# Token mixes formed from PSUM and a ScalarE-scaled shift, with the square kept in PSUM

## The edit

`xT` goes. `qT` gets a zero column in front, and an attention product has 289 columns, token n-1 of the half's first token ahead of it. ScalarE writes the product, shifted by a token, times 1 - mu into `prev` (once for each of the two mixes), and VectorE forms each mix in one instruction from the product in PSUM, mu and `prev`; the second one frees the bank. `kmix` and `rmix` hold both halves, and all mixes of the next batch are made in steps 4 to 7 of the second half, with one attention product before and one behind each down-projection of steps 3 to 6. VectorE's square is written back to its PSUM bank, `sq_lo` follows at once and reads it there, and ScalarE makes `sq_hi` itself with Square from its relu; an up-projection waits for `sq_lo` of two steps earlier instead of for the square. In batch 0 the products of the second half stand behind the first half's gates, and the order of the weight splits on VectorE is changed. Buffers that lay over the early staging area are moved so that they no longer do.

The core of the diff (declarations of buffers and semaphores left out):

```diff
@@ -400,16 +407,10 @@
             wait_full(e, u)
             if t == 0 and not (isinstance(b, int) and b == 0):
                 wait_full(e, att_use(b - 1, "xT", 7))
-            copy(e, qT[:, :, t:S:NT], misc(u)[:, 0:NC * TOK].rearrange("p (c n) -> p c n", c=NC)).then_inc(misc_free[u[0]], 1)
-
-    def attended(e, b, h, cs):
-        for c in cs:
-            u = att_use(b, "xT", NC * h + c)
-            wait_full(e, u)
-            if h == 0 and c == 0:
-                after(e, kmix_ready, 2 * b)
-                after(e, rmix_ready, 2 * b)
-            copy(e, xT[:, c, 1 + h * HALF:1 + (h + 1) * HALF], misc(u)[:, 0:HALF]).then_inc(misc_free[u[0]], 1)
+            copy(e, qT[:, :, 1 + t:S + 1:NT], misc(u)[:, 0:NC * TOK].rearrange("p (c n) -> p c n", c=NC)).then_inc(misc_free[u[0]], 1)
+
+    def mixed(e, b, h):
+        wait_read(e, att_use(b, "xT", NC * h + NC - 1))
 
...
@@ -664,7 +665,7 @@
             for c in cs:
                 u = att_use(b, "xT", NC * h + c)
                 wait_free(pe, u)
-                pe.matmul(misc(u)[:, 0:HALF], kvn[:, c], qT[:, c, h * HALF:(h + 1) * HALF],
+                pe.matmul(misc(u)[:, 0:HALF + 1], kvn[:, c], qT[:, c, h * HALF:(h + 1) * HALF + 1],
                           start=True, stop=True).then_inc(misc_full[u[0]], 1)
 
...
+            if isinstance(b, int) and b == 0 and h == 0:
+                attend(0, 1, range(NC))
             pe.wait_ge(xk_hi_done, m + 1)
             pe.wait_ge(xk_lo_done, m + 1)
             if isinstance(b, int) and b == 0 and h == 0:
                 chunks_ready(pe, K_READY)
 
             def up(f):
-                after(pe, sq_ready, NF * m + (f - 1))
+                after(pe, sq_lo_done, NF * m + (f - 1))
...
                 if beside and h == 1:
                     if f in (1, 2):
                         q_turn(b + 1, range(3 * f - 3, 3 * f - 1))
-                    if f in (3, 4):
-                        attend(b + 1, f - 3, range(0, 2))
+                    if 3 <= f < 7:
+                        attend(b + 1, (f - 3) // 2, range((f - 3) % 2 * 2, (f - 3) % 2 * 2 + 1))
                 down(f)
                 if beside and h == 1:
                     if f in (1, 2):
                         q_turn(b + 1, range(3 * f - 1, 3 * f))
-                    if f in (3, 4):
-                        attend(b + 1, f - 3, range(2, NC))
+                    if 3 <= f < 7:
+                        attend(b + 1, (f - 3) // 2, range((f - 3) % 2 * 2 + 1, (f - 3) % 2 * 2 + 2))
 
         pe.wait_ge(const_in, DMA)
         pe.wait_ge(filled, 3)
...
@@ -736,7 +739,6 @@
         kv(0)
         q_turn(0, range(NT))
         attend(0, 0, range(NC))
-        attend(0, 1, range(NC))
         chunks_ready(pe, R_READY)
...
+        def scale_prev(b, h, cs):
+            for c in cs:
+                u = att_use(b, "xT", NC * h + c)
+                if isinstance(b, int) and b == 0:
+                    act.wait_ge(omu_ready, 1)
+                wait_full(act, u)
+                for a in (1, 0):
+                    act.activation(prev[:, c % 2, a], misc(u)[:, 0:HALF], ACT.Identity, scale=omu[:, a, c:c + 1]).then_inc(prev_made, 1)
+
...
-            act.copy(xk_hi[:, h], kmix[:]).then_inc(xk_hi_done, 1)
+            act.copy(xk_hi[:, h], kmix[:, h]).then_inc(xk_hi_done, 1)
...
-                if isinstance(b, int) and b == 0 and h == 0 and c == 0:
-                    act.wait_ge(chunk_lo_done[0], 3)
-                    act.wait_ge(chunk_lo_done[1], 2)
                 act.activation(gate[:, c], misc(u)[:, 0:HALF], ACT.Sigmoid).then_inc(misc_free[u[0]], 1)
                 if isinstance(b, int) and b == 0 and h == 0:
                     if c == 0:
                         mixed_hi_k(0, 0)
                     chunk_hi(R_READY + 5 + c)
+            if isinstance(b, int) and b == 0 and h == 0:
+                scale_prev(0, 1, range(NC))
 
             def hi(f):
-                act.wait_ge(sq_ready, NF * m + (f + 1))
                 after(act, sq_used, NF * m + (f - 3))
-                act.copy(sq_hi[:, f % RING], sq[:, f % 2]).then_inc(sq_hi_done, 1)
+                act.wait_ge(relu_ready, NF * m + (f + 1))
+                act.activation(sq_hi[:, f % RING], relu1[:], ACT.Square).then_inc(sq_hi_done, 1)
 
             for f in range(NF):
                 act.wait_ge(kp_full, NF * m + (f + 1))
                 after(act, sq_ready, NF * m + f)
-                if isinstance(b, int) and b == 0 and h == 0 and f == 0:
-                    act.wait_ge(chunk_lo_done[0], K_READY // 2)
-                    act.wait_ge(chunk_lo_done[1], K_READY // 2)
+                after(act, sq_hi_done, NF * m + f)
                 act.activation(relu1[:], bank[4 + f % 2][:, 0:HALF], ACT.Relu).then_inc(relu_ready, 1)
                 hi(f)
                 if h == 0:
@@ -955,8 +963,8 @@
                 if h == 1 and beside:
                     if f in (2, 3):
                         q_turned(nc.scalar, b + 1, range(3 * (f - 2), 3 * (f - 1)))
-                    if f in (4, 5):
-                        attended(nc.scalar, b + 1, f - 4, range(NC))
+                    if f >= 4:
+                        scale_prev(b + 1, (f - 4) // 2, range(f % 2 * 2, f % 2 * 2 + 2))
                     if f == 6:
                         mixed_hi_r(b + 1, 0)
                     if f == NF - 1:
...
@@ -984,16 +992,21 @@
         q_turned(nc.scalar, 0, range(0, NT, 2))
         for n in range(R_READY, R_READY + 3):
             chunk_hi(n)
-        attended(nc.scalar, 0, 0, range(0, NC, 2))
         for n in range(R_READY + 3, R_READY + 5):
             chunk_hi(n)
-        for c in range(NC):
+
+        def first_hi_r(c):
             if c < NC - 1:
                 act.wait_ge(rmix_first, c + 1)
             else:
                 act.wait_ge(rmix_ready, 1)
             act.copy(xr_hi[:, 0, c], rmix[:, 0, c]).then_inc(xr_hi_first if c < NC - 1 else xr_hi_done, 1)
-            attended(nc.scalar, 0, 1, range(c, c + 1))
+
+        for c in range(NC):
+            scale_prev(0, 0, range(c, c + 1))
+            if c:
+                first_hi_r(c - 1)
+        first_hi_r(NC - 1)
...
+        def mix(b, h, cs):
+            m = 2 * b + h
+            for c in cs:
+                u = att_use(b, "xT", NC * h + c)
+                x = misc(u)[:, 1:1 + HALF]
+                first = isinstance(b, int) and b == 0
+                if c == 0:
+                    if not first:
+                        wait_full(dve, use(b - 1, f"gate{h}", 3))
+                    after(dve, xk_hi_done, m - 1)
+                    after(dve, xk_lo_done, m - 1)
+                dve.wait_ge(prev_made, 8 * m + (2 * c + 2))
+                dve.scalar_tensor_tensor(out=rmix[:, h, c], in0=x, scalar=mus[:, 1, c:c + 1], in1=prev[:, c % 2, 1], op0=ALU.mult,
+                                         op1=ALU.add).then_inc(*((rmix_first, 1) if c < NC - 1 else (rmix_ready, 1)))
+                dve.scalar_tensor_tensor(out=kmix[:, h, c], in0=x, scalar=mus[:, 0, c:c + 1], in1=prev[:, c % 2, 0], op0=ALU.mult,
+                                         op1=ALU.add).then_inc(misc_free[u[0]], 1)
+
+        def first_lo_r(c):
+            if c < NC - 1:
+                dve.wait_ge(xr_hi_first, c + 1)
+            else:
+                dve.wait_ge(xr_hi_done, 1)
+            ins = dve.tensor_tensor(xr_lo[:, 0, c], rmix[:, 0, c], xr_hi[:, 0, c].bitcast(F32), ALU.subtract)
+            if c == NC - 1:
+                ins.then_inc(xr_lo_done, 1)
 
...
         def mixed_lo_k_first():
-            dve.wait_ge(kmix_ready, 1)
             dve.wait_ge(xk_hi_done, 1)
-            dve.tensor_tensor(xk_lo[:, 0], kmix[:], xk_hi[:, 0].bitcast(F32), ALU.subtract).then_inc(xk_lo_done, 1)
+            dve.tensor_tensor(xk_lo[:, 0], kmix[:, 0], xk_hi[:, 0].bitcast(F32), ALU.subtract).then_inc(xk_lo_done, 1)
 
...
-        def mix_diff(b, h):
-            m = 2 * b + h
-            for c in range(2):
-                wait_read(dve, att_use(b, "xT", NC * h + 2 + c))
-            prev = xT[:, :, h * HALF:(h + 1) * HALF]
-            after(dve, xk_hi_done, m)
-            after(dve, xk_lo_done, m)
-            dve.tensor_tensor(kmix[:], xT[:, :, 1 + h * HALF:1 + (h + 1) * HALF], prev, ALU.subtract).then_inc(diff_done, 1)
-
-        def mix_r(b, h):
-            m = 2 * b + h
-            prev = xT[:, :, h * HALF:(h + 1) * HALF]
-            dve.wait_ge(diff_done, m + 1)
-            if not (isinstance(b, int) and b == 0):
-                wait_full(dve, use(b - 1, f"gate{h}", 3))
-            for c in range(NC):
-                ins = dve.scalar_tensor_tensor(out=rmix[:, h, c], in0=kmix[:, c], scalar=mus[:, 1, c:c + 1], in1=prev[:, c],
-                                               op0=ALU.mult, op1=ALU.add)
-            ins.then_inc(rmix_ready, 1)
-
-        def mix_k(b, h):
-            m = 2 * b + h
-            prev = xT[:, :, h * HALF:(h + 1) * HALF]
-            for c in range(NC):
```

(90 more changed lines are left out.)

## The program it belongs to

```python
# linear attention: q softmaxed over features, k over tokens
kv = np.einsum('bhsd,bhse->bhde', k_s, v)
x = np.einsum('bhsd,bhde->bhse', q_s, kv)           # -> (B, S, D)
# channel mix
x_prev = np.concatenate([zeros, x[:, :-1, :]], axis=1)   # token n-1
xk = mu_k * x + (1.0 - mu_k) * x_prev
xr = mu_r * x + (1.0 - mu_r) * x_prev
k = np.maximum(xk @ w_k, 0.0)
v = k * k @ w_v
r = 1.0 / (1.0 + np.exp(-(xr @ w_r)))
x2 = r * v
# third stage (not touched): real part of a 2D FFT, layer norm, two-layer MLP
```

## Baseline

| | |
|---|---|
| time, median of 3 runs | 1673.87 us (1673.07 to 1678.48) |
| the profiled execution, its own time | 1674.51 us |
| its span in the profile | 1672.7 us |
| TensorE busy | 1591.4 us, 95% |
| VectorE busy | 789.6 us, 47% |
| ScalarE busy | 488.3 us, 29% |
| GpSimd busy | 360.0 us, 22% |
| mean granted TensorE clock, share of full speed | 0.987 |

### Profiler output for the unedited kernel

One profiled execution on the slowest core, in us unless ns is written; L12 is line 12 of the kernel. 1 busy time (PEld: TensorE's weight loads), 2 busy tenths in 40 slices (PEclk: granted clock), 3 DMA queues, 4 the chain that ended last, 5 costly groups with the idle time before them and its releaser, 6 DMA issues.

```text
span 1672.7 us, 25813 instructions
## 1 busy us (share of the span) xinstructions
PE 1591.4 (95%) x9776; PEld 1428.6 (85%) x9776; DVE 789.6 (47%) x1368; ACT 488.3 (29%) x916; POOL 360.0 (22%) x216
## 2 busy tenths in 40 slices
PE   3799999999999998899999999999999999999998
PEld 3698989898989898899988888888888888888887
DVE  6866676757585855478872312222222222122211
ACT  3444444444444444244443211111111111111110
POOL 2243333333242424477722000000000000000000
PEclk9899999999999999899999999999999999999999
DMA  7532323141414002256662110202020202020100
GB/s 159 126 98 58 87 56 91 50 98 43 105 36 112 29 28 86 70 186 210 204 205 88 38 63 1 75 0 75 0 75 0 75 0 75 0 75 0 50 1 26
DMA packets 163933, 119.48 MB, mean 71 GB/s; under 512 B 119141, under 2 KB 136742, under 8 KB 161830
## 3 DMA queue, kind: packets, MB, share of 16 engines
q1 hardware_dynamic: 163878, 118.74, 24.2%
HBM read 80.96 MB, written 37.75 MB: 71 GB/s over the span
## 4 chain that ended last, share of the span: by engine, by line
PE 74%; DVE 12%; issue 6%; ACT 4%; DMA 2%; POOL 0%; SPq 0%; DVEq 0%; ACTq 0%; POOLq 0%
PE bank L319 23%; PE bank L321 23%; PE bank L320 23%; DVE sq_lo L1231 2%; DMA x2T<-x_scratch 2%; DVE sq L1237 2%; PE bank L667 2%; DVE kmix L1198 1%; ACT kn L890 1%; PE bank L773 1%; DVE kvn L1118 1%; PE bank L656 1%; PE bank L763 1%; ACT relu L938 1%; ACT qn L897 1%
## 5 line engine op out<-in xcount | busy, mean ns | idle before, releaser
L1432 DVE SCALAR_TENSOR_TENSOR h_lo<-bank,h_hi 128x512 fp32r<-128x512 f32 x144 | 99.6, 692 | 565.5 <-ACT h_hi L1051 565.5
L1051 ACT ACTIVATE h_hi<-bank 128x512 fp32r<-128x512 f32 x144 | 86.2, 598 | 657.9 <-PE bank L321 657.9
L319 PE MATMUL bank<-unT_hi,w_hi 128*128 128x512 f32 x576 | 224.2, 389 | 1.7 <-DVE unT_lo L1382 1.7
L321 PE MATMUL bank<-unT_hi,w_lo 128*128 128x512 f32 x576 | 224.1, 389 | 0.0
L320 PE MATMUL bank<-unT_lo,w_hi 128*128 128x512 f32 x576 | 224.1, 389 | 0.0
L319 PE MATMUL bank<-sq_hi,wv_hi 128*128 128x288 f32 x512 | 162.2, 317 | 33.1 <-DVE sq_lo L1231 31.6
L319 PE MATMUL bank<-xk_hi,wk_hi 128*128 128x288 f32 x512 | 158.1, 309 | 2.5 <-DVE sq L1237 1.4
L321 PE MATMUL bank<-sq_hi,wv_lo 128*128 128x288 f32 x512 | 152.8, 298 | 0.0
L320 PE MATMUL bank<-xk_lo,wk_hi 128*128 128x288 f32 x512 | 152.8, 298 | 0.0
L320 PE MATMUL bank<-sq_lo,wv_hi 128*128 128x288 f32 x512 | 152.8, 298 | 0.0
L321 PE MATMUL bank<-xk_hi,wk_lo 128*128 128x288 f32 x512 | 152.4, 298 | 0.0
(11 more groups left out here) (171 smaller groups left out, 3681.4 us busy)
## 6 DMA issues: line engine op xcount, KB each, us to landing
kn<-in_k SPq DMA_DIRECT2D x64, 144.0 KB, 3.2
qn<-in_q SPq DMA_DIRECT2D x64, 144.0 KB, 3.3
vn<-in_v SPq DMA_DIRECT2D x64, 144.0 KB, 3.6
x_scratch<-x2o SPq DMA_DIRECT2D x64, 144.0 KB, 2.0
x2f_scratch<-x2f SPq DMA_DIRECT2D x32, 288.0 KB, 2.6
x2fT<-x2f_scratch SPq DMA_DIRECT2D x8, 1152.0 KB, 6.7
x2T<-x_scratch SPq DMA_DIRECT2D x8, 1152.0 KB, 7.1
u_scratch<-ub SPq DMA_DIRECT2D x48, 192.0 KB, 2.6
```

The source lines that it names most:

```text
L319: nc.tensor.matmul(out_, l_hi, r_hi, start=first, stop=False)
L321: return nc.tensor.matmul(out_, l_lo, r_hi, start=False, stop=last)
L1051: act.activation(h_hi[:, f % RING], bank[4 + f % 2][:], ACT.Relu).then_inc(h_hi_done, 1)
L1432: dve.scalar_tensor_tensor(out=h_lo[:, f % RING], in0=bank[4 + f % 2][:], scalar=0.0, in1=h_hi[:, f % RING].bitcast(F32), op0=ALU.max, op1 ...
```

## Expected

The prediction took TensorE to set the pace, so only its idle time can be saved: 24 us gained, less 4 us in the tails and 6 us at the start, gives 14 us, 1660 us, range 1650 to 1675.

## Timing with the edit

The edit saved 1.9% of the run time.

| | before | after |
|---|---|---|
| time, median of 4 runs each | 1675.31 us | 1643.61 us |
| the profiled execution, its own time | 1674.51 us | 1645.42 us |
| its span | 1672.7 us | 1643.6 us |
| TensorE busy | 1591.4 us | 1580.6 us |
| VectorE busy | 789.6 us | 710.3 us |

The ratio is 0.9814, 95% interval 0.9801 to 0.9826: faster by about 32 us between the medians, more than twice the 14 us of the forecast and outside its range.

The account below looks back on a forecast made before the run.

Parts of the forecast that it names:

- Faster: Whole kernel: the change makes it faster, chance 0.74, against 0.15 within 0.3% and 0.11 slower.
- the mixes' place in that order: First halves: most TensorE waits for the low part come from VectorE putting the mixes between the square and its low part.
- the price of the gain: TensorE's idle time removed: about 4 us in the first half, 9 in the last batch, 11 in six passes, 24 together.
- Six passes: Batch loop: about 1.9 us less in each of six passes, from first halves and the maxima, 11 us.
- The last batch: Last batch: about 9 us of TensorE's waits removed, of 9.4 us held there.
- The tail of the second half: Second half's end: last down-projection gets its input about 1.7 us late, costing 0.5 us a batch, 4 us.
- The start: Before the first up-projection: weight buffers reloaded later and the second half's mixes ahead of it cost 5 to 7 us.

## Looking back

### Why the prediction was wrong in size

**The main cause of the outcome.** TensorE hardly stops any more for the low part of the square (`sq_lo`), above all because that instruction no longer reads two operands from SBUF and so no longer stands still while GpSimd works. With the square put back into an SBUF buffer, and all else of the change kept, apart from the waits that go with it, the kernel took 1668.85 us instead of 1643.61: 25.2 of the 31.7 us won are gone, 20.7 of them traced to the channel mix. That GpSimd is what holds the instruction was shown on the kernel before: with nothing but GpSimd's first folds (its first work for the Fourier stage) moved 2 us later, out of the low part's way, it fell from 9.24 to 0.46 us and the time by 10.4 us. In the first halves of the loop's passes the moved mixes alone remove the same stops.

In the Trainium skill, the page "SBUF — State Buffer", section "Who interferes with whom", says that a VectorE instruction with two SBUF inputs contends with a GpSimd instruction that reads SBUF, that the later one waits in full, and that one with at most one SBUF input, outside certain fast modes, does not contend. By that rule the traces agree: 9.24 us with two SBUF operands beside the folds, 0.46 us with one in PSUM beside the same folds. The wait was longer than one GpSimd instruction, though: it lasted until the last of six that followed one another had ended.

**Faster: right, and for half a reason.** The forecast saw that TensorE's waits for the low part would shrink and that VectorE's order mattered. It put the waits down to the mixes' place in that order: "Most of these waits come from VectorE putting the mixes (four STTs each, plus a difference) between the square and its low part in a first half." For the passes this holds in part: with the mixes moved and the square left as it was, the six passes took 13.9 us less, and TensorE had no stop left in their first halves. With the square changed and the mixes left, they took 20.9 us less, with both 22.4: the two parts remove the same stops, and each does most of it alone. For the last batch the step failed: with the mixes moved alone, its first half still took 43.56 us instead of 44.96, with the stop of 7.5 us in it, and the whole kernel took 1671.84 us, the same as before within the interval, as the start lost 10.5 us. With the square changed alone that half took 32.39 us and the kernel 1633.94 us. The row that told the story was there beforehand: the low part's median was 458 ns and its maximum 9,241.

**The step that put the size wrong** is the price of the gain: 24 us, taken from the idle time that the lists of TensorE's waits name, less 4 us for a later end of the second halves. The passes and the last batch gave 22.4 and 15.8 us, 38 us together, with that later end already in. The next two paragraphs say what the lists left out.

**Six passes, forecast 11 us less the tails; measured 22.4 us.** A first half became 4.0 us shorter, where 1.9 us were expected from the idle time that the waits list (the forecast's own terms, 1.1 to 1.2 and 0.6, give 1.7 to 1.8). The list is not the price. In one first half of before, TensorE stopped seven times, for 2.4 us of idle time in all. But groups of twelve matmuls that follow without a stop overlap by 0.16 us, and one that starts behind a stop lasts 1.86 instead of 1.77 us, so each stop costs about 0.25 us more: 2.4 + 7 x 0.25 = 4.2 us. After, one stop of 0.35 us is left, by the same count 0.6 us. The difference, 3.6 us, covers most of the 4.0 us measured. Where no stop was left, with the mixes moved alone, a first half was 4.2 us shorter, as this count gives. The forecast also took the 5.4 us of the first half for a part of the 27.1 us listed from 100 to 800 us; its largest stop, 4.42 us, lies at 83 us and outside of them, so more of the 27.1 us belonged to the passes than it allowed.

**The last batch, forecast 9 us; measured 15.8 us.** The three stops in its first half were 1.65, 1.82 and 7.53 us, 11.0 us in all, and part of the work behind them ran at the lower granted clock (0.70 to 0.82 over three stretches): a down-projection group took 3.25 us instead of 1.77. The forecast took 9.4 us from a window's list of waits and counted neither the stop of 1.65 us outside it nor the clock. The first two stops look like the third, one instruction further ahead: just before the low part VectorE subtracts a piece of the next stage's matrices, with two SBUF operands, and that took 2.68 us where such a piece took 0.43 us shortly before, ending 0.3 us behind GpSimd's `xr_lo`. The second stop has the same picture beside `xk_lo`. The first one's rows, in the kernel before:

```profile
653.01 2.65 POOL L1471 TENSOR_TENSOR xr_lo<-rmix,xr_hi 128x1152 fp32r<-128x1152 f32 x1 [9.12 <-ACT xr_hi L904]
653.27 2.68 DVE L442 TENSOR_TENSOR feat_lo<-stage_dft,feat_hi 128x260 fp32r<-128x260 f32 x1 [0.15 <-ACT feat_hi L434]
```

After the change the low part stands ahead of that work, and the half has no stop. That GpSimd holds this subtraction too is read from the rows; no run tests it.

**The tail of the second half, forecast 0.5 us more a batch; measured about 0.35 us.** The step held: the last relu comes late, behind ScalarE's copies and cast, and TensorE stops for 0.71 us. The size of the stop was over-estimated (1.7 us), and it takes the place of a stop of 1.08 us before, where the low part took 1.75 us beside GpSimd's `xr_lo`. With the square put back into SBUF the stop was 2.31 us. Only seven second halves prepare a next batch, so 0.5 us each are 3.5 us, and not the forecast's 4.

**The start, forecast 6 us later with 4 us won back in the first half; measured 8.3 us later at the end of the first half.** The first up-projection came 9.6 us later (72.32 against 62.73), and a new stop of 3.85 us for the next batch's maxima took back most of what the first half saved. Of the two causes named, weight buffers reloaded late was the larger: putting the weight splits back among the first mixes moved the first up-projection 7.6 us forward and the time to 1638.09 us.

**What the other parts are worth.** The square's part alone took 1633.94 us and the whole change 1643.61: beside the changed square, the moved mixes and batch 0's order together cost 9.7 us. A pass of the loop is 78.5 us with them and 78.8 us without; the loss is the start's: VectorE begins to gate the first half's result at 111.25 us with them and at 97.83 us without. Not tried: the changed square without ScalarE's own Square, the low part's new place behind the square without the rest, and the mixes in second halves with the old start; so how much of the 1633.94 us is the operand's place and how much the order is not shown.

### What to carry to other kernels

When one group's maximum is many times its median, look what the other engines did during the long ones before laying the wait on the order of the work: here an instruction of VectorE on a critical chain that read two SBUF tiles took up to 9.24 us instead of 0.46 beside GpSimd's work, and one operand in PSUM, or GpSimd's work moved by 2 us, removed that. Price a stop of TensorE by the distance between neighbouring groups, not by its listed idle time alone, and look at the granted clock behind long ones. Where a change has two parts, time them apart, and each stretch by itself: here one part gave 40 us alone, and the other (the moved mixes with the new order of the start), which gave 13.9 us in the passes and lost 10.5 in the start, looked like nothing in its total.

### What the runs showed of the hardware that was not expected

- A waiting VectorE instruction was not let in between GpSimd instructions that follow one another: the low part, recorded from 671.28 us, outlasted the rest of two subtractions and additions and all four folds, to 680.52 us. GpSimd did not slow down: 5.25 us for its pair of 1152 columns beside the waiting instruction, 5.33 us beside one that did not wait.
- A stop of TensorE cost about 0.25 us more than its idle time at full clock (worked out above from the distance of groups of twelve matmuls), and a stop of 7.5 us was followed by a group that took 3.25 us instead of 1.77 us.
